# Attention stage: the order of score products, turned blocks and value bursts on TensorE, and who copies which unit

**Trace summary.** The page is one execution under the profiler, slowest core; times in us unless marked ns, Lnnn a source line. Parts: engine busy times, 40 slices in busy tenths (PEclk is TensorE's granted clock), DMA queues, the critical chain, the costliest instruction groups (busy, mean ns, idle before and its releaser), DMA issues.

```text
span 701.7 us, 10787 instructions
## 1 busy us (share of the span) xinstructions
PE 679.3 (97%) x3646; PEld 525.3 (75%) x3646; DVE 370.4 (53%) x661; ACT 300.3 (43%) x580; POOL 240.8 (34%) x236
## 2 busy tenths in 40 slices
PE   7999999999999999999999999999999999999995
PEld 3667676667767678888888888888885788888884
DVE  5856566567665656567535645544396611333110
ACT  5757577566776732223311233122254322443221
POOL 4887455637560570044007201700001212121111
PEclk9999999999999999999999999999999999999998
DMA  9913124042100430003001100010155531011011
GB/s 264 308 48 113 52 63 114 1 113 69 46 23 12 133 120 0 1 1 120 1 1 60 60 0 0 0 61 1 61 178 166 207 140 60 31 32 46 31 60 50
DMA packets 22224, 49.94 MB, mean 71 GB/s; under 512 B 3288, under 2 KB 5720, under 8 KB 22168
## 3 DMA queue, kind: packets, MB, share of 16 engines
q1 hardware_dynamic: 19184, 41.07, 18.7%
q0 software_dynamic: 2480, 7.87, 3.4%
q10 hardware_dynamic: 504, 0.29, 0.1%
HBM read 42.92 MB, written 6.55 MB: 71 GB/s over the span
## 4 chain that ended last, share of the span: by engine, by line
PE 88%; DVE 4%; ACT 3%; issue 2%; DMA 1%; POOL 0%; ACTq 0%; POOLq 0%; DVEq 0%
PE ps L1646 9%; PE ps L1589 8%; PE ps L1632 7%; PE ps L1749 6%; PE ps L1787 6%; PE ps L1751 6%; PE ps L1789 6%; PE ps L1750 6%; PE ps L1788 6%; PE ps L1847 3%; PE ps L1849 3%; PE ps L1848 3%; PE ps L1882 3%; PE ps L1880 3%; PE ps L1881 3%
## 5 line engine op out<-in xcount | busy, mean ns | idle before, releaser
L1102 DVE TENSOR_REDUCE neg_max<-ps 128x1 f32<-128x768 f32 x96 | 91.0, 948 | 17.1 <-PE ps L1589 17.1
L871 ACT ACTIVATE relu<-ps 128x512 f32<-128x512 f32 x48 | 28.7, 598 | 166.3 <-PE ps L1751 166.3
L805 ACT ACTIVATE probs<-ps,neg_max 128x768 f32<-128x768 f32 x96 | 87.0, 911 | 3.9 <-DVE neg_max L1102 3.9
L1632 PE MATMUL ps<-cst,probs 128*128 128x128 f32 x576 | 84.0, 276 | 2.9 <-DVE pt L1115 1.3
L817 ACT ACTIVATE pt<-ps 128x384 f32<-128x384 f32 x144 | 66.5, 495 | 37.0 <-PE ps L1632 36.1
L1632 PEld LDWEIGHTS ps<-cst,probs 128*128 128x128 f32 x576 | 65.0, 141 | 14.4 <-DVE pt L1115 6.3
L1749 PE MATMUL ps<-xt_hi,wi_hi 128*128 128x512 f32 x192 | 75.7, 394 | 0.0
L1787 PE MATMUL ps<-wo_hi,g_hi 128*128 128x512 f32 x192 | 74.8, 390 | 0.0
L1751 PE MATMUL ps<-xt_hi,wi_lo 128*128 128x512 f32 x192 | 74.8, 389 | 0.0
L1789 PE MATMUL ps<-wo_hi,g_lo 128*128 128x512 f32 x192 | 74.7, 389 | 0.0
L1750 PE MATMUL ps<-xt_lo,wi_hi 128*128 128x512 f32 x192 | 74.7, 389 | 0.0
(11 more groups left out here) (204 smaller groups left out, 1314.7 us busy)
## 6 DMA issues: line engine op xcount, KB each, us to landing
w_raw<-w SPq DMA_DIRECT2D x16, 512.0 KB, 6.5
raw_q<-qT SPq DMA_DIRECT2D x30, 192.0 KB, 4.4
raw_k<-kT SPq DMA_DIRECT2D x29, 192.0 KB, 4.0
wi_raw<-w_in SPq DMA_DIRECT2D x4, 1024.0 KB, 5.1
wo_raw<-w_out SPq DMA_DIRECT2D x4, 1024.0 KB, 5.3
pair_raw<-kT SPq DMA_DIRECT2D x8, 384.0 KB, 7.1
pair_raw<-qT SPq DMA_DIRECT2D x8, 384.0 KB, 6.5
v_sb<-v SPq DMA_DIRECT2D x16, 192.0 KB, 2.5
```

What stands on the lines that cost most here:

```text
L805: nc.scalar.activation(probs[s][:, :], score_bank(s), ACT.Exp, bias=neg_max[:, s:s + 1], accum_out=row_sum[:, c, r, 0:1]).then_inc(exp_don ...
L1102: nc.vector.tensor_reduce(neg_max[:, s:s + 1], score_bank(s), AX, ALU.max, negate=True).then_inc(max_done, 1)
L1632: last_mm = nc.tensor.transpose(unit(tt, h, first, i < EARLY, i - 1 < EARLY)[:, P * u:P * u + P], probs[tt % BUFFERS][:, P * kt:P * kt + P ...
```

**Old kernel.**

- time, median of 3 (lowest to highest): 707.58 us (704.15 to 707.82)
- the profiled execution: its own time / its span: 703.51 us / 701.7 us
- PE busy: 679.3 us (97%)
- DVE busy: 370.4 us (53%)
- ACT busy: 300.3 us (43%)
- granted TensorE clock, mean: 0.997 of full
- window 200 to 230 us (late attention): PE / PEld / DVE / ACT busy: 29.05 / 22.07 / 19.75 / 21.66 us of 30
- window 184.3 to 198.3 us (one burst to the next): PE / DVE / ACT busy: 13.71 / 9.27 / 9.38 us of 14.0

**Task.**

```python
q_bits = (np.einsum('bhsd,dk->bhsk', q, proj) > 0)
k_bits = (np.einsum('bhsd,dk->bhsk', k, proj) > 0)
mask = q_bucket[:, :, :, None] == k_bucket[:, :, None, :]      # buckets: the 6 bits as a number
scores = scale * np.matmul(q, k.transpose(0, 1, 3, 2))
scores = np.where(mask, scores, -1000000000.0)
scores = scores - np.max(scores, axis=-1, keepdims=True)
attn = np.exp(scores)
attn = attn / (np.sum(attn, axis=-1, keepdims=True) + 1e-09)
out = np.matmul(attn, v)
```

**Patch.** At an ordinary step one turned block of tile tt stands behind each of the first three of the four score products of tile tt + 3 (the first unit), and the second unit stands behind the fourth. At the burst's step one more set of scores, of tile tt + 4, is issued ahead of the burst; the step behind it has its scores between its two units, and the step after that has only its two units. VectorE now copies the second units of the tiles t for which tile t + 3 carries no mask piece (1, 4, 7, 8, 9, 10, where it was 0, 1, 4, 7, 10, 11); ScalarE both units of the others. The numbers of products, blocks, copies and exponentials stay the same.

```diff
--- before.py
+++ after.py
@@ -41,6 +41,7 @@
             (2, 1): (2, 0), (3, 0): (2, 1), (3, 11): (2, 2), (4, 0): (2, 3), (4, 11): (2, 4), (5, 0): (2, 5)}
 MASK_TILES = (2, 3, 5, 6, 8, 9)
 MASK_UNITS = len(MASK_TILES)
+DVE_TILES = tuple(t for t in range(SEQ // P * 2) if (t + 3) % (SEQ // P * 2) not in MASK_TILES)
 BACK_PARTS = ((0, 2), (2, 3))
 BACKS = CHUNKS_PER_PAIR * len(BACK_PARTS)
 EARLY = 2
@@ -115,14 +116,22 @@
 
 def kept_by_act(i, tt, half):
 
-    both = len(MASK_TILES)
-    return (i * (TILES_PER_PAIR + both) + tt + sum(t in MASK_TILES for t in range(tt + 1)) + 1
-            - (half == 0 and tt in MASK_TILES))
+    both = TILES_PER_PAIR - len(DVE_TILES)
+    return (i * (TILES_PER_PAIR + both) + tt + sum(t not in DVE_TILES for t in range(tt + 1)) + 1
+            - (half == 0 and tt not in DVE_TILES))
 
 
 def kept_by_dve(i, tt):
 
-    return i * (TILES_PER_PAIR - len(MASK_TILES)) + sum(t not in MASK_TILES for t in range(tt + 1))
+    return i * len(DVE_TILES) + sum(t in DVE_TILES for t in range(tt + 1))
+
+
+def steps_behind_values(i, tt):
+
+    bursts = [value_step(0, i < EARLY)]
+    if i > 0:
+        bursts += [value_step(1, i - 1 < EARLY), value_step(0, i - 1 < EARLY) - TILES_PER_PAIR]
+    return next((tt - step for step in bursts if 0 <= tt - step <= 2), None)
 
 
 def tile_unit(i, tt, half):
@@ -812,7 +821,7 @@
 
                     act.wait_ge(pv_done, i * CHUNKS_PER_PAIR + (c - 1))
                 q = P * (j % CHUNK_TILES)
-                for h in range(2 if tt in MASK_TILES else 1):
+                for h in range(1 if tt in DVE_TILES else 2):
                     act.wait_ge(units_done, tile_unit(i, tt, h) + 1)
                     nc.scalar.activation(pt[c][z][:, 3 * h:3 * h + 3, q:q + P],
                                          unit(tt, h, first, early, prev_early).rearrange("p (k q) -> p k q", k=3),
@@ -1104,7 +1113,7 @@
 
             def keep_second_unit(i, tt):
 
-                if tt in MASK_TILES:
+                if tt not in DVE_TILES:
                     return
                 c, z, j = head_tile(tt, i < EARLY)
                 if i > 0:
@@ -1555,7 +1564,7 @@
                                                   inv_wide[c][:, j, :, :].rearrange("p z d -> p (z d)"), ident)
                 return last_mm
 
-            def scores(i, tt, first, last):
+            def scores(i, tt, first, last, turned=None):
 
 
                 c, z, j = head_tile(tt, i < EARLY)
@@ -1587,6 +1596,8 @@
                 for a, b, start in ((qa[side][z], ka[side][z], True), (qb[side][z], kb[side][z], False)):
                     for lo, hi in ((0, 512), (512, SEQ)):
                         last_mm = mm(bank[:, lo:hi], a[:, P * j:P * j + P], b[:, lo:hi], start=start, stop=not start)
+                        if turned and not (lo and not start):
+                            turn_block(*turned, 2 * (not start) + (lo > 0))
                 if (i, tt) in PIECE_AT:
                     last_mm = hash_piece(*PIECE_AT[i, tt], beside(tt % BUFFERS, MASK_W))
                 if tt in MASK_TILES and not last:
@@ -1602,7 +1613,7 @@
 
             def unit_kept(i, tt, h):
 
-                if h == 1 and tt not in MASK_TILES:
+                if h == 1 and tt in DVE_TILES:
                     pe.wait_ge(second_units_kept, kept_by_dve(i, tt))
                 else:
                     pe.wait_ge(units_kept, kept_by_act(i, tt, h))
@@ -1615,7 +1626,21 @@
                     return i - 1, 1
                 return None
 
+            def turn_block(i, tt, first, kt):
+                h = kt // 3
+                if kt % 3 == 0:
+                    may_turn(i, tt, h, first)
+                u = kt % 3
+                turned = nc.tensor.transpose(unit(tt, h, first, i < EARLY, i - 1 < EARLY)[:, P * u:P * u + P],
+                                             probs[tt % BUFFERS][:, P * kt:P * kt + P], ident)
+                if u == 2:
+                    turned.then_inc(units_done, 1)
+
             def turn_probs(i, tt, h, first):
+                for kt in range(3 * h, 3 * h + 3):
+                    turn_block(i, tt, first, kt)
+
+            def may_turn(i, tt, h, first):
                 if first and tt == 0 and h == 0:
                     pe.wait_ge(bits_done, MASK_UNITS // 2)
                 if h == 0:
@@ -1627,11 +1652,6 @@
                     unit_kept(i, tt - 1, 1 if product else h)
                 elif not first:
                     unit_kept(i - 1, TILES_PER_PAIR - 1, h)
-                for u in range(3):
-                    kt = 3 * h + u
-                    last_mm = nc.tensor.transpose(unit(tt, h, first, i < EARLY, i - 1 < EARLY)[:, P * u:P * u + P],
-                                                  probs[tt % BUFFERS][:, P * kt:P * kt + P], ident)
-                last_mm.then_inc(units_done, 1)
 
             def times_v(i, c, now, tt):
 
@@ -1647,19 +1667,31 @@
                                      start=(kt == 0), stop=(kt == QT - 1))
                 last_mm.then_inc(pv_done, 1)
 
+            def next_scores(i, tt, turned=None):
+
+                i, tt = i + tt // TILES_PER_PAIR, tt % TILES_PER_PAIR
+                if i < PAIRS:
+                    scores(i, tt, i == 0, i == PAIRS - 1, turned)
+                return i < PAIRS
+
             def pair(i, first, last_):
                 for tt in range(TILES_PER_PAIR - last_):
+                    behind = steps_behind_values(i, tt)
                     if first and tt == 0:
                         turn_probs(i, tt, 0, first)
                         turn_probs(i, tt, 1, first)
                         scores(i, BUFFERS - 1, True, False)
-                    if tt < TILES_PER_PAIR - BUFFERS:
-                        scores(i, tt + BUFFERS, first, last_)
-                    elif not last_:
-                        scores(i + 1, tt + BUFFERS - TILES_PER_PAIR, False, i + 1 == PAIRS - 1)
-                    if not (first and tt == 0):
+                        next_scores(i, tt + BUFFERS)
+                    elif behind == 1:
                         turn_probs(i, tt, 0, first)
+                        next_scores(i, tt + BUFFERS + 1)
                         turn_probs(i, tt, 1, first)
+                    else:
+                        if behind == 2 or not next_scores(i, tt + BUFFERS, (i, tt, first)):
+                            turn_probs(i, tt, 0, first)
+                        turn_probs(i, tt, 1, first)
+                        if behind == 0:
+                            next_scores(i, tt + BUFFERS + 1)
                     if tt == value_step(0, i < EARLY):
                         times_v(i, 0, i, tt)
                     if not first and tt == value_step(1, i - 1 < EARLY):
```

**Outcome.** The kernel now needs 0.54% more time.

The changed kernel took 708.26 us (median of 15 runs, 707.67 to 709.52), the kernel before 704.62 us (15 runs, 702.35 to 707.82). The ratio is 1.0054, with a 95% interval of 1.0038 to 1.0070: slower by 3.6 us. By these the kernel before has 702.1 us (13 of the 17 spans taken beside the first four experiments, 700.8 to 702.3) and the changed one 706.4 us (15 spans, 705.8 to 707.7), a loss of 4.3 us.

What follows compares the result with a forecast made beforehand. TensorE's queue was taken to bound attention, with only its waits to be won. Filled waits less new waits behind the bursts were put at a net 0.25 us for each of 16 bursts, 4 us: 703.5 us, range 696.5 to 710.

Steps and rivals of the forecast that it cites:

- TensorE's queue bounds attention, the rest is untouched: Attention stage, first 250 us: TensorE's queue sets the time and only its waiting can be won, some 15 us.
- The interleaving makes no product shorter: Ordinary steps: six turned blocks keep 0.11 us each and the same ten weight loads, so little gain.
- The interleaving eats a little slack, about 0.2 us, and costs nothing in the likeliest case: Ordinary steps: the previous tile's units must be copied about 0.2 us sooner after they were turned.
- The scores ahead fill the wait in front of the bursts, the two tiles behind wait about 0.4 us: At each burst: 0.7 us of scores fill a 0.5 us average wait; a just-turned unit costs about 0.4 us.
- ScalarE's next exponential starts 0.3 to 0.6 us sooner: Behind a burst: ScalarE's copies end sooner, its exponential starts 0.3 us earlier, 0.6 where VectorE takes a copy.
- VectorE's copies away from the mask pieces: Second-unit copies between 80 and 200 us: no longer behind a mask piece, removing most of 2.5 us waiting.
- The rival for a slower time: Attention: just-turned-unit waits and earlier copy demand outweigh gains, +0.25 us a burst, 711.5 us; slower by over 0.5%: 0.24.

Runs made afterwards that it cites:

- the first four experiments: Changed kernel with interleaving undone, scores ahead undone, VectorE's old tiles, or both units before the scores: 0.9995, 1.0104, 1.0080, 1.0102 of the kernel before.

**Why the prediction was wrong.**

The cause of the slower time is the interleaving of turned blocks with score products: with it undone alone the kernel took 0.9995 of the kernel before (0.9977 to 1.0013), and with it 1.0054. In the trace it costs 0.68 us for each middle pair of heads (30.43 against 29.75 us from burst to burst), and the median of the spans at a mean clock of 0.996 or more is 706.4 us with it and 701.6 us without. It costs because VectorE's work comes later. Three turned blocks of 0.11 us each now stand ahead of the inverse-sum piece that VectorE waits for, so VectorE begins on it 0.34 us later behind the first score weights (1.57 instead of 1.23 us), and with it come late the row maximum and VectorE's copy. In two steps of each pair TensorE's queue then waits for that copy. Each of them is 0.34 us longer, and no other step of the pair differs by more than 0.02 us.

- *TensorE's queue bounds attention, the rest is untouched:* right. From the start of the last burst to the end the span has 450.8 us before and 450.0 after.
- *The interleaving makes no product shorter:* right. A step in which nothing waits takes 1.36 us either way. Six turned blocks went at 0.11 us each. The Trainium skill ("TensorE: Matmul & The Clock Gate", "LDWEIGHTS (loading the stationary operand)") gives about P / 1.2 ns for a load of P columns, an estimate of 107 ns for 128; the distance from block to block agrees, while the load of a single block is recorded at 0.14 us.
- *The interleaving eats a little slack, about 0.2 us, and costs nothing in the likeliest case:* this is the step that failed. It weighed only when the blocks ask for a free bank, and left out what the blocks delay: the piece behind the scores comes three blocks later, VectorE's row maximum and copy with it, and TensorE waits for that copy. The forecast put the term at nothing, its rival at 0.05 us a step (4 us); it measured 0.68 us a pair, as two steps of 0.34 us. The earlier demand is there too, and larger than assumed: the first block asks for its bank 0.57 us sooner behind the first score weights (0.13 against 0.70), about 0.35 us sooner after the unit's last block by an estimate from the same rows, and it waits 0.26 us in some steps. But such a step is no longer for it (1.64 us with the interleaving and without), and with the three blocks moved one score product later, so that no first block is listed as waiting, 0.65 of the 0.68 us stayed.
- *The scores ahead fill the wait in front of the bursts, the two tiles behind wait about 0.4 us:* the mechanism was right and the balance was not. The wait in front (0.34 and 0.70 us in a pair) went, gaps of 0.49 and 0.63 us behind the bursts came. With the scores ahead and VectorE's new tiles, and without interleaving, a pair took 29.75 us against 29.67, where 0.25 us gained for each burst was forecast.
- *ScalarE's next exponential starts 0.3 to 0.6 us sooner:* it started 1.1 us sooner behind the burst that was read (2.33 against 3.47 us after the first weights), and it bought no time that could be measured: without the interleaving, but with the scores ahead, the kernel took the time of the kernel before.
- *VectorE's copies away from the mask pieces:* right in sign. With the old tiles put back in the changed kernel a pair took 30.55 us instead of 30.43, 0.12 us, about 1 us in all. The forecast took most of 2.5 us in 120 for it, 0.6 us a pair.

The rival for a slower time, at 711.5 us, named a wait for a unit just turned and earlier demand for copies. It had the sign right, and was 3.2 us off the measured 708.26, but neither of its two reasons is what the runs show. The wait behind the bursts stands also in the variant that is as fast as the kernel before, and the earlier demand makes no step longer; the loss comes from copies that are made later. So its sign was in good part luck, as is that the measured time lies within the range stated around 703.5 us.

A rule of the Trainium skill bears on this ("Perfetto Trace Analysis", "Identifying Performance Opportunities"): a gap that repeats on the engine that should be saturated can mean that too little on-chip memory is left for the next tile. Here the two unit banks are turned into, copied and turned into again in each step of 1.4 to 2.1 us, and each of the reorderings tried moved the gap to another copy. Whether more banks would close it no run here shows; the scores hold the other six.

What stays open is what earlier demand would cost if VectorE were not late. The variant with a single block between the scores had no wait for VectorE outside the step behind a burst and still kept 0.50 of the 0.68 us, but it also completed the first unit later.

**What to carry to other kernels.**

An interleaving on an in-order queue moves two times at once: the moved-up work asks for its inputs and its output buffer sooner, and the work that it is put between is complete later. Before making it, look which engine releases both, and how long the buffer's round trip (fill, copy, free) has been hidden under the work that is now split. Look also at what is signalled behind the split work: here the engine that waited for it was itself the one whose copy was wanted next, and 0.34 us of delay came back as 0.34 us of waiting. The engine's own steps did not become shorter here, so there was nothing to pay for it.

Where several short waits of one queue are each released by copies of the same few buffers, their sum is no budget: here 1.04 us of waits in front of the bursts were filled, 1.12 us appeared behind them, and the time stayed. Compare variants by the distance between two equal events in the trace; here it repeated to 0.01 us, where the runs of the kernel before spread from 702.35 to 707.82 us.

**What the hardware showed unexpectedly.**

A dip of the granted TensorE clock in an untouched stage can hide or double a change of this size. In the variant without scores ahead the window from 460 to 560 us, in the layers behind attention, has a clock of 0.97 of full (1.00 in the changed kernel). PE was busy 99.75 us of 100 there in both. The part from its last burst on took 453.8 us (710.6 less 256.8) instead of 450.0, 3.8 us more, where the whole change costs 4.3. No trace here shows what sets such a dip off.
